# Early loads placed in the order of the work, weights split where they land, and new orders for a recurrence with two MLP stages

## The chip, the cores and the metric

The kernel runs on one core of one Trainium2 chip. The metric is the device time of one execution in microseconds (us). For the kernel before it is 630.59 us, the median of 3 runs (629.99 to 630.98).

## The reference

The inputs are r, k, v, w of shape 4 x 8 x 768 x 48 (batch, heads, time, head dimension), u (8 x 48) and the weights of two dense stages. All are float32. First a linear recurrence with a decay, per batch and head:

```python
for t in range(S):
    cur = np.einsum('bhd,bhe->bhde', u[None] * kt, vt)
    y[:, :, t] = np.einsum('bhd,bhde->bhe', rt, state + cur)
    state = wt[:, :, :, None] * state + np.einsum('bhd,bhe->bhde', kt, vt)
```

Its output, x of shape 4 x 768 x 384, goes through two stages:

```python
h = np.maximum(xt @ w_tok1, 0.0) @ w_tok2          # over time: 768 -> 256 -> 768
u = x + h.transpose(0, 2, 1)
x = u + np.maximum(u @ w_ch1, 0.0) @ w_ch2         # over channels: 384 -> 1536 -> 384
gate = 1.0 / (1.0 + np.exp(-gate_pre))             # gate_pre: causal convolution of x, 5 taps
out = (gate * (x @ w_val)) @ w_out
```

## The kernel before, in words

**Units.** Time is cut into units of 256 steps, three for each of the 4 batches: units s = 0 to 11. One unit holds all 8 heads as 4 pairs. The recurrence inside a unit is solved by halving: on levels m = 1, 2, 4, 8, 16, 32 the products of r with k fill one band of blocks of a matrix `at`, and between two levels r and k are multiplied by the decays of their blocks.

**Words.** The order of everything is written by hand in four strings, PROLOGUE, FIRST, TRIP and TAIL, which `program()` turns into the list PROGRAM. Each engine walks that list and does its own part of every word, so the strings set the order on each engine; semaphores do the rest. A word `name:s` is about unit s (counted from the batch's first): F, the first operands and r times u, on the scalar engine (ACT); W, the first multiplication by the decay (`carry(s, 1)`) and the joined decays (`join_decays`), on the vector engine (DVE); L1 to L32, a level: 64 small products on the tensor engine (PE), then DVE multiplies r and k for the next level (`carry`) and copies the products into `at` (`into_a`; ACT copies those of L16 and L32 for units 0 to 2); T, k turned back by PE and copied by ACT; D, the products for the states; R, the states of the first batch on DVE; A and B, the outputs; Z, the outputs split into a high and a low part. P is one unit's share of the token products. Words `name.j.g` are of the dense stages of the batch before, tile j of 256 steps: G1 and U are the token stage, C1.j.g and C2.j.g the channel stage in six groups g of 256 hidden columns, X its sum, tap, gate, V, M, S and O the gated stage.

**Precision.** Each dense product is made of three, with high and low parts of both operands; so a weight is split once, by word `w:n` for chunk n of 20: ACT rounds the high part, DVE subtracts for the low one (`split_weight`). Chunks are landed in two stages, which are the buffers `gate` and `xf` of later work, in turn (`stage`). A chunk's load therefore waits until the chunk two before it is split.

**Loads.** The SP queue issues them: u, r and k of unit 0 in one transfer, w (the decays) of unit 0, masks, the identity, then units 1 and 2, two chunks and two v, all at once (`load_rk`, `load_w`, `load_v`, `load_weight`); the other loads stand at the words `w:n`, `L16:0`, `W` and `B`.

**PSUM.** Products of levels, T, D and A take three pairs of banks in turn (two from the dense stage on); a block waits until the block that had its pair was read. C1, U, V, O and G1 share a ring of two banks. The output of C1 goes to one of two halves of `hid` (g % 2), which ACT may write again when C2 of two groups before is through (`c2_done`).

Of the kernel before, what the change touches and what calls it, by code (L numbers as in the profile page):

```python
# [48 lines left out]
def slot(par, p):  # L49
# [17 lines left out]
    S.0.0 M.0.1 C1.1.2 S.0.1 C2.1.1 O.0.0 T:1 C1.1.3 C2.1.2 W:2 C1.1.4 D:1 L2:2 C2.1.3 C1.1.5 L4:2 L1:2 C2.1.4
    C2.1.5 X.1.0 U.2.0 L8:2 tap.1.0 C1.2.0 tap.1.1 tap.1.2 gate.1.0 A:1 C1.2.1 B:1 Z:1 V.1.0 tap.1.3 M.1.0
    tap.1.4 gate.1.1 C2.2.0 S.1.0 M.1.1 L16:2 F:3 C1.2.2 S.1.1 L32:2 C2.2.1 O.1.0 T:2 C1.2.3 W:3 C2.2.2 C1.2.4
    D:2 L2:3 C2.2.3 C1.2.5 L4:3 C2.2.4 L8:3 C2.2.5 X.2.0 A:2 L1:3 B:2 Z:2 tap.2.0 tap.2.1 G1.0.0 tap.2.2 tap.2.3  # L70
    G1.0.1 V.2.0 gate.2.0 M.2.0 tap.2.4 gate.2.1 S.2.0 M.2.1 L16:3 S.2.1 O.2.0
"""
TRIP = """
    U.0.0 L32:0 F:1 C1.0.0 C1.0.1 C2.0.0 C1.0.2 T:0 C2.0.1 W:1 C1.0.3 L2:1 D:0 C2.0.2 C1.0.4 C2.0.3 L4:1 L1:1
    C1.0.5 C2.0.4 C2.0.5 X.0.0 L8:1 U.1.0 L16:1 A:0 tap.0.0 C1.1.0 tap.0.1 tap.0.2 C1.1.1 gate.0.0 B:0 Z:0 V.0.0
# [1 line left out]
    D:1 L2:2 O.0.0 C2.1.3 C1.1.5 L4:2 L1:2 C2.1.4 C2.1.5 X.1.0 U.2.0 L8:2 tap.1.0 tap.1.1 C1.2.0 tap.1.2
    gate.1.0 C1.2.1 A:1 L16:2 B:1 Z:1 V.1.0 tap.1.3 M.1.0 tap.1.4 gate.1.1 F:3 C2.2.0 S.1.0 M.1.1 C1.2.2 S.1.1
    L32:2 C2.2.1 O.1.0 T:2 C1.2.3 W:3 C2.2.2 C1.2.4 L2:3 D:2 C1.2.5 C2.2.3 L4:3 L1:3 C2.2.4 L8:3 A:2 C2.2.5
    X.2.0 B:2 Z:2 L16:3 tap.2.0 tap.2.1 G1.0.0 tap.2.2 tap.2.3 G1.0.1 V.2.0 gate.2.0 M.2.0 tap.2.4 gate.2.1  # L80
    S.2.0 M.2.1 S.2.1 O.2.0
"""
TAIL = """
    U.0.0 C1.0.0 C1.0.1 C2.0.0 C1.0.2 C2.0.1 C1.0.3 C2.0.2 C1.0.4 C2.0.3 C1.0.5 C2.0.4 C2.0.5 X.0.0 U.1.0
    tap.0.0 tap.0.1 C1.1.0 C1.1.1 tap.0.2 gate.0.0 tap.0.3 tap.0.4 gate.0.1 V.0.0 M.0.0 C2.1.0 C1.1.2 M.0.1
    C2.1.1 S.0.0 S.0.1 C1.1.3 C2.1.2 C1.1.4 C2.1.3 C1.1.5 C2.1.4 O.0.0 C2.1.5 X.1.0 U.2.0 tap.1.0 tap.1.1 C1.2.0
    tap.1.2 gate.1.0 tap.1.3 C1.2.1 C2.2.0 C1.2.2 tap.1.4 gate.1.1 V.1.0 M.1.0 C2.2.1 M.1.1 S.1.0 S.1.1 C1.2.3
# [1048 lines left out]
```

## Time and profile before

| | |
|---|---|
| median of 3 runs | 630.59 us (629.99 to 630.98) |
| profiled execution | 630.29 us, span 628.5 us |
| PE busy | 591.7 us (94% of the span) |
| DVE busy | 398.3 us (63%) |
| ACT busy | 218.0 us (35%) |
| first product | 10.74 us after the start of the span |
| first C1 block (the dense work is continuous from here) | 91.96 us |

Shares of busy time are means over stages of different kinds: 12 to 90 us are the recurrence of the first batch with small products, 92 to 500 us dense products with the next batches' recurrence between them, the rest the last batch's dense stages. A row that ends in [x <-y] says that the engine was idle for x us before it and what ended that; "issue" means that the profile shows nothing that it waited for.

### The profile page before, as it was taken

To read this page: it belongs to the slowest core of one execution; us is meant where nothing else is said; L and a number is where in the kernel's file an instruction comes from. 1 tells how busy PE (TensorE), PEld (TensorE's weight loads), DVE (VectorE), ACT (ScalarE), POOL (GpSimd) and SP (SyncE) were. 2 spreads that over 40 slices of the span, in tenths; PEclk is the share of its full clock that TensorE was granted. 3 is DMA by queue.
4 is the path that set the end of the run, shared out by engine and by line. 5 is a ranking of instruction groups with operands and counts; after the bars stand their busy time and mean duration, and the time that the engine had idled before them with its cause. 6 is when DMAs were issued, how large, how long until landed. Compare 5 with 4: busy or idle time off the path is not lost.

```text
span 628.5 us, 22739 instructions
## 1 busy us (share of the span) xinstructions
PE 591.7 (94%) x10444; PEld 573.6 (91%) x10444; DVE 398.3 (63%) x672; ACT 218.0 (35%) x407; POOL 40.0 (6%) x67
## 2 busy tenths in 40 slices
PE   3758899999999999999999999999999999999997
PEld 3657799999999899999999999999999999999996
DVE  5987797884784774586584693577484362452626
ACT  4336545235243135125135134225233132221313
POOL 0000000300300200200300200200300200000000
PEclk9999799999999989999999999999999999999999
DMA  8551744031031030103112120003000000000001
GB/s 247 165 161 34 212 133 126 33 86 36 23 87 56 3 86 26 32 4 84 57 34 79 32 86 27 32 3 86 28 4 27 2 25 2 0 2 24 4 1 50
DMA packets 13328, 35.19 MB, mean 56 GB/s; under 512 B 1584, under 2 KB 7984, under 8 KB 11888
## 3 DMA queue, kind: packets, MB, share of 16 engines
q1 hardware_dynamic: 9776, 29.01, 16.1%
q10 hardware_dynamic: 3456, 4.72, 2.1%
q8 instruction: 82, 1.34, 0.9%
q14 instruction: 14, 0.11, 0.1%
HBM read 29.01 MB, written 4.72 MB: 54 GB/s over the span
## 4 chain that ended last, share of the span: by engine, by line
PE 85%; DVE 7%; issue 4%; ACT 2%; DMA 1%; DVEq 0%; SPq 0%; ACTq 0%
PE ps L840 85%; DMA w<-in_w_dram 1%; DVE gate L803 1%; DVE rk L627 1%; DVE rk_next L627 1%; DVE gate_last L803 1%; DVE at_next L686 0%; ACT x2s L475 0%; DVE us L760 0%; DVE wp L627 0%; ACT us L475 0%; DVE h L738 0%; DVE at L686 0%; ACT fk L499 0%; ACT xs L475 0%
## 5 line engine op out<-in xcount | busy, mean ns | idle before, releaser
L840 PE MATMUL ps<-us,ch 128*128 128x256 f32 x1296 | 165.5, 282 | 1.8 <-DVE us L760 1.4
L840 PE MATMUL ps<-hid,ch 128*128 128x256 f32 x1296 | 165.1, 282 | 0.0
L840 PEld LDWEIGHTS ps<-us,ch 128*128 128x128 f32 x1296 | 157.1, 188 | 3.7 <-DVE us L760 2.2
L840 PEld LDWEIGHTS ps<-hid,ch 128*128 128x128 f32 x1296 | 157.1, 188 | 1.0
L738 DVE SCALAR_TENSOR_TENSOR hid<-ps,hid 128x512 fp32r<-128x512 f32 x72 | 49.8, 692 | 149.0 <-ACT hid L571 148.5
L571 ACT ACTIVATE hid<-ps 128x512 fp32r<-128x512 f32 x72 | 42.9, 596 | 158.5 <-PE ps L840 158.4
L840 PE MATMUL ps<-rk 48*64 48x32 f32 (+1 forms) x2240 | 47.3, 243 | 17.4 <-DVE rk L627 12.9
L840 PEld LDWEIGHTS ps<-rk 48*64 48x64 f32 (+1 forms) x2240 | 44.0, 162 | 20.9 <-issue 19.0
L803 DVE SCALAR_TENSOR_TENSOR gate<-xf,cw,gate 128x256 f32<-128x256 f32 x132 | 57.1, 480 | 2.1 <-ACT gate L551 1.2
L627 DVE TENSOR_TENSOR rk<-rk,wp 112x1024 f32<-112x1024 f32 x35 | 43.3, 1236 | 10.1 <-PE ps L840 10.0
L840 PE MATMUL ps<-outw,x2s 128*128 128x384 f32 x198 | 37.6, 340 | 3.0 <-ACT x2s L475 1.7
L840 PE MATMUL ps<-x2s,val 128*128 128x256 f32 x297 | 37.9, 284 | 0.0
L840 PEld LDWEIGHTS ps<-outw,x2s 128*128 128x128 f32 x198 | 33.8, 188 | 4.3 <-DVE gate_last L627 1.2
L840 PEld LDWEIGHTS ps<-x2s,val 128*128 128x128 f32 x297 | 36.5, 191 | 0.3
L686 DVE COPY_PREDICATED at<-masks,ps 128x512 f32<-128x512 uint8 (+1 forms) x36 | 34.0, 944 | 1.4 <-PE ps L840 1.0
L463 POOL TENSOR_TENSOR st<-st,wp 112x192 f32<-112x192 f32 x30 | 18.9, 631 | 250.5 <-ACT ds L475 248.6
L627 DVE TENSOR_TENSOR rk_next<-rk_next,wp 112x1024 f32<-112x1024 f32 x25 | 30.8, 1233 | 5.1 <-PE ps L840 5.1
L840 PE MATMUL ps<-tok,h 128*128 128x256 f32 x216 | 31.4, 289 | 0.6 <-DVE h L738 0.2
L840 PE MATMUL ps<-xs,tok 128*128 128x384 f32 x144 | 30.0, 370 | 0.0
L475 ACT ACTIVATE x2s<-xf 128x512 fp32r<-128x512 f32 (+1 forms) x22 | 10.3, 516 | 55.9 <-DVE xf L781 55.9
L840 PEld LDWEIGHTS ps<-tok,h 128*128 128x128 f32 x216 | 27.3, 189 | 1.7 <-ACT gate L475 1.3
L840 PEld LDWEIGHTS ps<-xs,tok 128*128 128x128 f32 x144 | 28.0, 210 | 0.4
(97 smaller groups left out, 629.2 us busy)
## 6 DMA issues: line engine op xcount, KB each, us to landing
rk<-in_rk_dram SPq DMA_DIRECT2D x7, 896.0 KB, 6.3
w<-in_w_dram SPq DMA_DIRECT2D x12, 448.0 KB, 3.9
vs<-in_v_dram SPq DMA_DIRECT2D x12, 384.0 KB, 6.5
rk_next<-in_rk_dram SPq DMA_DIRECT2D x5, 896.0 KB, 6.2
out_dram<-gate ACTq DMA_DIRECT2D x22, 192.0 KB, 1.9
...
```

The costliest lines, as they stand in the source:

```text
L463: nc.gpsimd.tensor_tensor(new, now, decay[:, :, q].unsqueeze(2).to_broadcast([RD, PAIRS, D]), ALU.mult).then_inc(st_decayed, 1)
L475: return nc.scalar.activation(out, in_, ACT.Copy)
L571: nc.scalar.activation(hid[:, HI, g % 2, :], ps[:, RING + use % 2, :], ACT.Relu)\
L627: return nc.vector.tensor_tensor(out, a, b_, ALU.mult)
L686: nc.vector.copy_predicated(out, may.unsqueeze(1).to_broadcast(list(out.shape)), src)\
L738: return nc.vector.scalar_tensor_tensor(out, bank, 0.0, hi.bitcast(F32), ALU.max, ALU.subtract)
L803: nc.vector.scalar_tensor_tensor(gate3[:, dt, :], xf[:, dt, k:k + TT], cw[:, dt, k:k + 1], gate3[:, dt, :], ALU.mult, ALU.add).then_inc(ta ...
L840: return nc.tensor.matmul(out, lhsT, rhs, start=start, stop=stop, skip_group_check=True, **kw)
```

## The change

1. **Loads as words.** New words r, k, d (decays), v, c (chunk n), i (identity) and q (convolution weights) stand in PROLOGUE and FIRST. SP issues such a load when the products of the last word before it that makes products (L, T, D, A, B) are done.
2. **r and k in two loads** of half the size on the same semaphore; `rk_in` is waited for at 32 a landing.
3. **Weights land in their own place**: chunk n goes to the low half of its final buffer (`raw(n)`), with a semaphore of its own, and is split there. Nothing waits for two stages any more; `gate` and `xf` are free from the start.
4. **u is loaded by ACT's queue**, and the identity later; PE waits for it at T of unit 0 instead of at its start.
5. **W multiplies first**: `carry(s, 1)` ahead of `join_decays(s, 2)`.
6. **New orders** in all four strings. Of them the first line of PROLOGUE and the end of TAIL:

```diff
 PROLOGUE = """
-    F:0 W:0 L2:0 L1:0 F:1 W:1 L4:0 w:0 F:2 L1:1 L2:1 L8:0 L4:1 w:1 W:2 L16:0 L8:1 L2:2 L16:1 w:2 L32:0 w:3 L4:2
...
+    c:0 F:0 W:0 L2:0 r:2 L1:0 F:1 L4:0 k:2 W:1 L8:0 c:1 L2:1 w:0 L1:1 d:2 i:0 L4:1 c:2 F:2 W:2 L16:0 r:3 v:0 c:3
...
 TAIL = """
...
-    C2.2.2 C1.2.4 C2.2.3 C1.2.5 C2.2.4 C2.2.5 X.2.0 tap.2.0 O.1.0 V.2.0 tap.2.1 tap.2.2 gate.2.0 tap.2.3
-    M.2.0 tap.2.4 gate.2.1 S.2.0 M.2.1 S.2.1 O.1.1 O.2.0
+    C1.2.4 C1.2.5 C2.2.4 C2.2.5 X.2.0 tap.2.0 O.1.0 O.1.1 tap.2.1 tap.2.2 tap.2.3 V.2.0 gate.2.0 M.2.0 tap.2.4
+    gate.2.1 S.2.0 M.2.1 S.2.1 O.2.0
```

Where C1 stands ahead of the C2 of two groups before: in TRIP `C1.0.0 F:1 C1.0.1 C1.0.2 C2.0.0` and `C1.1.4 L2:2 D:1 C1.1.5 C2.1.3`; in TAIL twice in each tile, as `C1.0.0 C1.0.1 C1.0.2 C1.0.3 C2.0.0 C2.0.1`.

The code, cut to its core:

```diff
+        with ExitStack() as landing_place:
+            raws = {name: landing_place.enter_context(nc.sbuf_tensor(f"raw_{name}", [P, 2, cols], F32))
+                    for name, cols in (("tok1", S // P * FT), ("tok2", FT // P * S), ("ch1", DT * FC), ("ch2", FC // P * DM))}
...
+        w_in = [sem(f"w_in{n}") for n in range(NW)]
+        def raw(n):
+            name, c0, cols, _ = chunks[n]
+            return raws[name][:, LO, c0:c0 + cols]
...
-            def load_rk(s):
+            def load_rk(s, sides=(0, 1)):
...
-                sp.dma_start(rk_sides[at][0:RD, :], rk[b, i]).then_inc(rk_in[at], 16)
+                for side in sides:
+                    cols = slice(side * PH * CH, (side + 1) * PH * CH)
+                    sp.dma_start(rk_sides[at][0:RD, cols], rk[b, i][:, cols]).then_inc(rk_in[at], 16)
...
             def load_weight(n):
-                need(sp, w_lo[n % 2], n // 2)
-                name, c0, cols, src = chunks[n]
-                sp.dma_start(stage[n % 2][:, 0:cols].rearrange("p (k n) -> p k n", k=src.shape[1]), src)\
-                    .then_inc(w_in[n % 2], 16)
+                if n == LATE_CHUNKS[0]:
+                    sp.wait_ge(y_done, 4 * SUPERS)
+                src = chunks[n][3]
+                sp.dma_start(raw(n).rearrange("p (k n) -> p k n", k=src.shape[1]), src).then_inc(w_in[n], 16)
+            def products_done(s, name):
+                if name == "T":
+                    sp.wait_ge(kt_done, s + 1)
+                elif name == "D":
+                    sp.wait_ge(ds_done, 4 * (s + 1))
+                elif name == "A":
+                    sp.wait_ge(y_half, 4 * (s + 1))
+                elif name == "B":
+                    sp.wait_ge(y_done, 4 * (s + 1))
+                else:
+                    sp.wait_ge(lev_done[int(name[1:])], 4 * (s + 1))
...
+            products = waited = None
             for kind, n, name in PROGRAM:
+                if kind == "att" and name in PAIR_STAGES + ("B",):
+                    products = (n, name)
+                if kind == "load":
+                    if products != waited:
+                        products_done(*products)
+                        waited = products
+                    load(name, n)
...
                 elif name == "W":
+                    carry(s, 1)
                     join_decays(s, 2)
-                    carry(s, 1)
                     join_decays(s, 4)
```

**The start of SP's queue**, before (rk is r and k, gate and xf here are the two landing stages):

```order
L416 DMA ut<-in_u_dram 112x4
L395 DMA rk<-in_rk_dram 112x2048
L402 DMA w<-in_w_dram 112x1024
L419 DMA masks<-in_mask_dram 128x1792
L420 DMA ident<-in_ident_dram 128x128
L395 DMA rk<-in_rk_dram 112x2048
L402 DMA w<-in_w_dram 112x1024
L413 DMA gate<-in_moe_w_tok_dram 128x3x256
L395 DMA rk<-in_rk_dram 112x2048
L402 DMA w<-in_w_dram 112x1024
L408 DMA vs<-in_v_dram 128x768
L413 DMA xf<-in_moe_w_tok_dram 128x3x256
```

and in the changed kernel:

```order
L411 DMA rk<-in_rk_dram 112x1024 x2
L418 DMA w<-in_w_dram 112x1024
L461 DMA masks<-in_mask_dram 128x1792
L411 DMA rk<-in_rk_dram 112x1024 x2
L418 DMA w<-in_w_dram 112x1024
L430 DMA raw_tok<-in_moe_w_tok_dram 128x3x256
L411 DMA rk<-in_rk_dram 112x1024 [waits lev_done2]
L411 DMA rk<-in_rk_dram 112x1024 [waits lev_done4]
L430 DMA raw_tok<-in_moe_w_tok_dram 128x3x256 [waits lev_done8]
L418 DMA w<-in_w_dram 112x1024 [waits lev_done1]
```

Unit 2's r, k and decays and the second chunk now stand behind products; u has left the queue.

**The start of DVE**, behind five memsets, before (w is the decays, wp the joined decays):

```order
L627 TENSOR_TENSOR wp<-w 112x512
L627 TENSOR_TENSOR rk<-rk,w 112x2x512
L627 TENSOR_TENSOR wp<-wp 112x256
L627 TENSOR_TENSOR rk<-rk,wp 112x2x256x2
L627 TENSOR_TENSOR wp<-wp 112x128
```

and in the changed kernel:

```order
L660 TENSOR_TENSOR rk<-rk,w 112x2x512
L660 TENSOR_TENSOR wp<-w 112x512
L660 TENSOR_TENSOR wp<-wp 112x256
L660 TENSOR_TENSOR rk<-rk,wp 112x2x256x2
L660 TENSOR_TENSOR wp<-wp 112x128
```

The multiplication that the first products take has moved ahead of the first join.

**The end of PE**, before (C2.2.5, O.1.0, V.2.0, O.1.1, O.2.0 are the last):

```order
L840 MATMUL ps<-us,ch 128x256 x18
L840 MATMUL ps<-hid,ch 128x256 x36
L840 MATMUL ps<-outw,x2s 128x384 x9
L840 MATMUL ps<-x_last,val 128x256 x27
L840 MATMUL ps<-outw,x2s 128x384 x9
L840 MATMUL ps<-outw,x_last 128x384 x18
```

and in the changed kernel:

```order
L869 MATMUL ps<-us,ch 128x256 x36
L869 MATMUL ps<-hid,ch 128x256 x36
L869 MATMUL ps<-outw,x2s 128x384 x18
L869 MATMUL ps<-x_last,val 128x256 x27
L869 MATMUL ps<-outw,x_last 128x384 x18
```

O.1.1 has moved from behind V.2.0 to ahead of it; two C1 blocks stand together ahead of the last two C2.

## Rows read from the trace of the kernel before

**Rows 1.** Busy time by stretch: length, PE busy (products), other engines, granted clock, DMA share, GB/s.

```profile
12.80:51.30 38.50, 27.32 (x927) 25.89 (x924) 34.08 (x45) 14.17 (x26) 0.00 (x0) 1.00 0.55 160
51.30:92.00 40.70, 35.40 (x1127) 32.76 (x1117) 33.41 (x79) 24.69 (x44) 0.00 (x0) 0.92 0.46 134
...
92.00:609.00 517.00, 511.60 (x8243) 1.00 0.13 38
...
69.80:76.50 6.70, 5.82 (x93) 0.51 0.99 288
```

The first two rows show PE, PE's weight loads, DVE, ACT and POOL; the last two PE alone.

**Rows 2.** Timeline of PE: start, length, what, idle time before and its end.

```profile
10.74 1.93 PE L840 MATMUL ps<-rk 48*64 48x32 f32 x64 [10.74 <-DVE rk L627]
...
19.76 1.22 PE L840 MATMUL ps<-fk 48*64 48x64 f32 x33 [2.72 <-issue]
...
41.00 2.61 PE L840 MATMUL ps<-rk 48*32 48x32 f32 x102 [2.88 <-issue]
...
46.36 1.24 PE L840 MATMUL ps<-fk 48*64 48x64 f32 x36 [1.98 <-issue]
...
73.00 4.07 PE L840 MATMUL ps<-xs,tok 128*128 128x384 f32 x12
...
80.31 2.39 PE L840 MATMUL ps<-xs,tok 128*128 128x384 f32 x12
...
91.96 4.56 PE L840 MATMUL ps<-us,ch 128*128 128x256 f32 x36 [0.17 <-issue]
```

**Rows 3.** DMA queues from 17 to 18 us: packets, MB, share of 16 engines.

```profile
q1 hardware_dynamic: 60, 0.25, 88.2%
q8 instruction: 1, 0.02, 7.4%
```

**Rows 4.** Waits of DVE, 12.8 to 51.3 us, then 51.3 to 92: total, times, longest.

```profile
DVE rk L627 <- PE ps L840: 4.0, 4, 1.9
DVE tok L633 <- ACT tok L475: 1.2, 2, 0.9
DVE at L686 <- PE ps L840: 1.0, 1, 1.0
...
DVE ch L633 <- ACT ch L475: 4.3, 3, 2.3
```

**Rows 5.** Timeline of DVE, unit 0's first join and multiplication.

```profile
8.77 0.69 DVE L627 TENSOR_TENSOR wp<-w 112x512 f32<-112x512 f32 x1 [2.76 <-DMA w<-in_w_dram]
9.38 1.22 DVE L627 TENSOR_TENSOR rk<-rk,w 112x1024 f32<-112x1024 f32 x1
```

**Rows 6.** Timeline of SP's queue: issue time and length.

```profile
0.73 0.38 SPq L416 DMA_DIRECT2D ut<-in_u_dram  x1
...
1.63 0.42 SPq L402 DMA_DIRECT2D w<-in_w_dram  x1
```

**Rows 7.** DMA issues of the decays: count, KB each, median us to landing.

```profile
w<-in_w_dram SPq DMA_DIRECT2D x12, 448.0 KB, 3.9
```

**Rows 8.** Busy time of ACT by stretch; the second holds unit 3's operands and one split.

```profile
51.00:61.00 10.00, 9.16 (x18) 1.00 0.16 43
...
67.90:71.40 3.50, 3.50 (x8) 0.79 0.63 196
```

**Rows 9.** Timeline of ACT: Z of unit 0.

```profile
67.23 0.79 ACT L475 ACTIVATE xs<-ps 128x768 fp32r<-128x768 f32 x1
```

**Rows 10.** Timeline of PE at the end: V.2.0, O.1.1, O.2.0.

```profile
615.36 3.82 PE L840 MATMUL ps<-x_last,val 128*128 128x256 f32 x27
620.22 1.86 PE L840 MATMUL ps<-outw,x2s 128*128 128x384 f32 x9 [1.04 <-DVE gate_last L627]
622.07 3.42 PE L840 MATMUL ps<-outw,x_last 128*128 128x384 f32 x18
```

**Rows 11.** The page's groups: the hidden layer's output on ACT and DVE, mean ns.

```profile
L738 DVE SCALAR_TENSOR_TENSOR hid<-ps,hid 128x512 fp32r<-128x512 f32 x72 | 49.8, 692 | 149.0 <-ACT hid L571 148.5
L571 ACT ACTIVATE hid<-ps 128x512 fp32r<-128x512 f32 x72 | 42.9, 596 | 158.5 <-PE ps L840 158.4
```

More of the change, by code:

```diff
@@ L62 @@
+    c:7 c:8 v:2 w:4 D:1 R:1 w:5 A:0 B:0 F:3 w:6 w:7 w:8 A:1 c:9 B:1 Z:0 r:4 D:2 R:2 q:0 v:3 Z:1 L1:3 P:0 c:10 k:4
+    W:3 w:9 w:10 A:2 B:2 Z:2 L2:3 P:1 L4:3 P:2 G1.0.0 G1.0.1 c:11 c:13 c:12 L8:3 F:4
 """
 FIRST = """
-    L8:0 w:11 U.0.0 w:12 L16:0 F:1 C1.0.0 w:13 C1.0.1 w:14 L32:0 C2.0.0 w:15 C1.0.2 T:0 w:16 C2.0.1 C2.0.2 W:1
-    C1.0.3 w:17 D:0 L2:1 C1.0.4 C2.0.3 w:18 L4:1 L1:1 C1.0.5 C2.0.4 w:19 C2.0.5 X.0.0 L8:1 U.1.0 L16:1 tap.0.0
-    A:0 C1.1.0 tap.0.1 tap.0.2 gate.0.0 C1.1.1 B:0 C2.1.0 Z:0 V.0.0 tap.0.3 M.0.0 F:2 tap.0.4 L32:1 gate.0.1
@@ L67 @@
[L67 to L71, printed above, removed]
+    U.0.0 w:11 L16:0 c:14 w:12 C1.0.0 C1.0.1 c:15 w:13 L32:0 w:14 w:15 w:16 c:16 C2.0.0 C2.0.1 C1.0.2 W:1 T:0 C1.0.3
@@ new lines @@
+    L2:1 D:0 c:17 c:18 C2.0.2 w:17 w:18 C1.0.4 c:19 L4:1 L1:1 w:19 C2.0.3 C1.0.5 C2.0.4 C2.0.5 X.0.0 L8:1 U.1.0 A:0
+    tap.0.0 tap.0.1 tap.0.2 L16:1 C1.1.0 B:0 Z:0 C1.1.1 tap.0.3 gate.0.0 tap.0.4 gate.0.1 C2.1.0 V.0.0 M.0.0 M.0.1
+    L32:1 C1.1.2 S.0.0 C2.1.1 T:1 S.0.1 O.0.0 F:2 C2.1.2 W:2 C1.1.3 D:1 L2:2 C2.1.3 C1.1.4 C1.1.5 L1:2 L4:2 C2.1.4
+    C2.1.5 X.1.0 tap.1.0 U.2.0 tap.1.1 tap.1.2 L8:2 A:1 C1.2.0 C1.2.1 tap.1.3 gate.1.0 tap.1.4 gate.1.1 B:1 Z:1
+    V.1.0 M.1.0 C2.2.0 F:3 L16:2 M.1.1 S.1.0 C2.2.1 S.1.1 C1.2.2 L32:2 O.1.0 T:2 C1.2.3 C2.2.2 C2.2.3 W:3 L2:3
@@ L72 @@
+    C1.2.4 C1.2.5 D:2 L4:3 C2.2.4 L8:3 C2.2.5 X.2.0 A:2 B:2 Z:2 tap.2.0 L1:3 tap.2.1 G1.0.0 tap.2.2 tap.2.3 G1.0.1
+    V.2.0 gate.2.0 M.2.0 tap.2.4 S.2.0 gate.2.1 M.2.1 S.2.1 L16:3 O.2.0
 """
 TRIP = """
-    U.0.0 L32:0 F:1 C1.0.0 C1.0.1 C2.0.0 C1.0.2 T:0 C2.0.1 W:1 C1.0.3 L2:1 D:0 C2.0.2 C1.0.4 C2.0.3 L4:1 L1:1
-    C1.0.5 C2.0.4 C2.0.5 X.0.0 L8:1 U.1.0 L16:1 A:0 tap.0.0 C1.1.0 tap.0.1 tap.0.2 C1.1.1 gate.0.0 B:0 Z:0 V.0.0
-    tap.0.3 M.0.0 tap.0.4 gate.0.1 F:2 C2.1.0 S.0.0 M.0.1 C1.1.2 S.0.1 L32:1 C2.1.1 C1.1.3 T:1 C2.1.2 W:2 C1.1.4
@@ L77 @@
[L77 to L81, printed above, removed]
+    U.0.0 L32:0 C1.0.0 F:1 C1.0.1 C1.0.2 C2.0.0 W:1 T:0 C2.0.1 C1.0.3 C2.0.2 L2:1 D:0 C2.0.3 C1.0.4 C1.0.5 L4:1 L1:1
@@ new lines @@
+    C2.0.4 C2.0.5 X.0.0 tap.0.0 L8:1 U.1.0 tap.0.1 L16:1 A:0 C1.1.0 C1.1.1 C2.1.0 tap.0.2 gate.0.0 V.0.0 B:0 tap.0.3
+    tap.0.4 M.0.0 gate.0.1 Z:0 L32:1 C1.1.2 M.0.1 F:2 C2.1.1 C2.1.2 S.0.0 W:2 C1.1.3 T:1 C1.1.4 L2:2 D:1 C1.1.5
+    C2.1.3 S.0.1 C2.1.4 L1:2 L4:2 O.0.0 C2.1.5 X.1.0 U.2.0 L8:2 A:1 tap.1.0 tap.1.1 tap.1.2 C1.2.0 L16:2 B:1 tap.1.3
+    C2.2.0 gate.1.0 tap.1.4 C1.2.1 C1.2.2 Z:1 V.1.0 M.1.0 S.1.0 gate.1.1 M.1.1 S.1.1 C2.2.1 L32:2 F:3 O.1.0 W:3
+    C2.2.2 T:2 C1.2.3 D:2 L2:3 C1.2.4 C2.2.3 L4:3 C2.2.4 L1:3 L8:3 C1.2.5 A:2 C2.2.5 X.2.0 B:2 Z:2 tap.2.0 L16:3
@@ L82 @@
+    tap.2.1 G1.0.0 tap.2.2 tap.2.3 G1.0.1 gate.2.0 V.2.0 M.2.0 tap.2.4 S.2.0 gate.2.1 M.2.1 S.2.1 O.2.0
 """
 TAIL = """
[L84 to L87, printed above, removed]
@@ L106, in program @@
                         out.append(("weight", int(n), None))
+                elif name in LOADS:
+                    out.append(("load", int(n), name))
                 elif s < NS:
@@ L279, in build @@
         x2s = sb("x2s", [P, 2, DT, TT], F32R)
+        with ExitStack() as landing_place:
+            for name in ("val", "out"):
+                raws[name] = landing_place.enter_context(nc.sbuf_tensor(f"raw_{name}", [P, 2, DT * DM], F32))
         def x2_of(b, j):
@@ L620, in _ @@
                     att(n, name)
-                else:
+                elif kind == "dense":
                     dense(n, *name)
@@ L833, in _ @@
                     att(n, name)
-                else:
+                elif kind == "dense":
                     dense(n, *name)
```

78 lines of the change are left out of this document (35 added, 43 removed).

## The prediction

> **What bounds the kernel now.** I read the busy time by stretch first [rows 1]. From 92 to 609 us the tensor engine (PE) is busy 511.6 of 517 us: there a change can win at most 5.4 us, and only by taking waits away. Before that PE stands 38.5 - 27.3 = 11.2 us of 12.8 to 51.3 and 5.3 us of 51.3 to 92, and the first product starts only at 10.74 [rows 2]. So the change is decided ahead of 92 us, with a remainder in the last 15 us.
>
> Who sets the pace there? The vector engine (DVE) is busy 34.1 of 38.5 us, then 33.4 of 40.7 [rows 1]. PE's own stops have two kinds [rows 2]. The one before 10.74 waits for DVE. The ones before 19.76, 41.00 and 46.36 are marked "issue" and stand inside a block of 64 like products that waits for nothing between its first and its last. For these I looked at the DMA by windows of one us. Beside each of them lies one packet of 16 KB on the queue of kind "instruction"; for the first it is at 17 to 18 us, while the loads' queue fills 88% of the DMA engines [rows 3]. I read it so: PE runs out of instructions, and their next piece comes late because loads are under way. DVE then waits for PE: its waits from 12.8 to 51.3 are 4.0 us on PE for the decays' products, 1.0 on PE for a copy and 1.2 on the scalar engine (ACT) for weight splits [rows 4]. The 1.9 us of these at 12.79 are the first round of products and stay; 4.3 us are left.
>
> The granted clock reads 1.00 nearly everywhere; only in 69.8 to 76.5 us it is 0.51, the level of 1.2 GHz [rows 1]. There the 12 products of P:0 take 4.07 us; 12 like them, at 80.31, take 2.39 [rows 2]. Blocks of the first 60 us I cost at their own durations (1.93 us for 64 at 10.74), whatever clock they had.
>
> **The change, part by part.**
>
> *Start.* W:0 now multiplies the decay into r and k first and joins decays after. The join took 8.77 to 9.38 [rows 5], so the first products can start 0.61 us earlier. The load of u leaves SP's queue: its 0.38 us issue stood ahead of everything [rows 6]. But r and k are now two issues, so w of unit 0, for which DVE waits, is issued as late as before, at 1.63; only the bytes ahead of it start 0.44 us earlier. I take 0.3 of that (between 0 and 0.44). ACT issues u while it waits for r and k anyway: free, and 0.4 us if that cover were gone. Term: **-0.9** (-0.6 to -1.05). First product near 9.8.
>
> *Paced loads and the order up to unit 2's L8.* Before, thirteen transfers were issued within the first 7 us; now eight stand ahead of the first wait (r and k of two units, two decays, the masks, one chunk), and the rest wait for products. I walked DVE's and PE's new orders by hand, each step with the duration that it has in the timeline of before. From the first wait on, DVE has the same work as in 12.79 to 51.3 less one split (w:3 moved behind): 34.1 - 0.9 = 33.2 us. It starts at 11.8, and nearly each turn finds its products done: the products of L4:1 are done at 24.9 and wanted at 26.3, of L16:0 at 26.5 and 30.4, of L2:2 at 31.4 and 34.5, of L16:1 at 34.9 and 38.0, of L32:0 at 39.1 and 41.2. It ends at 45.7, with 0.7 us of waits. Before, it stood at 51.3 less that split, 50.4. The 4.7 us between contain the 0.9 of the start: term **-3.8**. Its ends: -4.3 (all the waits go) and 0 (the stops stay). What covers the late loads: unit 2's decays are now issued after L1:1, at 22.6 in my walk, and land 3.9 us later [rows 7], at 26.5, for a turn at 28.3. The slack is 1.8 us; if the landing took twice as long, 2.1 us would be lost.
>
> Here the page "Runtime: NRT & Kernel Launch" of the Trainium skill, section "Instruction fetch mechanics", speaks against the change: instructions come in 16 KiB blocks by a DMA that is, it says, mostly hidden. The packet size agrees with the trace; the stops inside blocks do not. By that rule the pacing would win nothing, which is the second rival.
>
> *51.3 to 92 us.* Here ACT is busy 9.2 of the first 10 us [rows 8]. In the new order the chunks 3 and 4 are split after unit 0's keys are turned back, and unit 3's operands (F:3) and a further split stand ahead of Z:0. F:3 and one split are 3.5 us of ACT [rows 8], two splits 1.7 more: 5.2 us that were done elsewhere. The walk ends ACT's Z:0 at 66.4; before it ran from 67.23 to 68.02 [rows 9], so this is only 1.6 us earlier; but behind it F:3 is already done, so that L1:3 need not wait for it, and P:0 and Z:2 follow 4 us earlier than before. C1.0.0, the start of the dense stretch, comes out at 87.3 against 91.96, as early as the two terms above make it. Term: **0** between +3.1 (Z:0's 1.6 is all that is left) and -1.7 (P:0 at 2.39 instead of 4.07 [rows 2]).
>
> *Dense stretch, 92 to 609.* r and k as two loads, weights in their own place, and the new orders add no products. SP has one more issue per unit, while it waits most of the time: free. Chunk 16 is loaded only after unit 3's L32, and ACT stands until it has landed: by the walk it is back 9.5 us after C1.0.0 begins, and next needed at 11.8. If the cover fails, a microsecond or two. Term: **0**, between -2 of the 5.4 us [rows 1] and +2.
>
> *Tail.* O.1.1 moves ahead of V.2.0. Now PE stands 1.04 us after V.2.0, before O.1.1 [rows 10]. With O.1.1's 1.86 us ahead, V.2.0 runs from 617.1 to 620.9 and the last O.2.0 starts when ACT has made the gate's high half, near 621.1, instead of 622.07; its second half is ready at 622.2, before PE asks at 623.4. Term: **-0.9** (-1.1 to +0.2).
>
> Sum: -0.9 - 3.8 + 0 + 0 - 0.9 = -5.6. The profiled execution took 630.29 us (its span of 628.5 and 1.79 around it); that gives 624.7. The median shown, 630.59, is 0.3 above it, so I forecast **625.0**. Bounds of the terms together: 617 to 634; they will hardly all fall on one side.
>
> **The rivals.**
>
> *ACT becomes the bound.* Z:0 and what hangs on it are only 1.6 us earlier, and the tail gives 0.9: 630.6 - 2.5 = 628.1. For it: ACT at 92% [rows 8]. Against: F:3, for which PE waited behind Z:0, is done by then.
>
> *The stops stay.* If they do not come from loads, only the start and the tail are left: 630.6 - 1.8 = 628.8. For it: the stop before 46.36 is 1.98 us long with a single chunk's load just ahead of it. Against: 17.0 to 19.8, one of the two longest, lies where loads fill the DMA [rows 2, 3].
>
> *More than that.* The denser PE work after 40 us keeps the clock at 2.4 GHz through P:0 (-1.7) and half of the 7.3 us that DVE waits from 51.3 to 92 [rows 1], 4.3 of them for ACT's splits [rows 4], goes too: 625.0 - 5.3 = 619.7. Against: those waits are for ACT, which gets no less work.
>
> *Slower: the hidden layer's two buffers.* In TRIP and TAIL the block C1.j.g now stands ahead of C2.j.(g-2) at ten places (four in the two trips, six in the tail), so ACT may not write its output until that C2 is through. If PE then waits for ACT and DVE, each place costs 0.60 + 0.69 = 1.29 us [rows 11]: all ten 12.9 us, 637.9; from six on the kernel is slower than before. Against: between such a C1 and its own C2 stand two other blocks, over 4 us of PE work, and the ring's other bank is free.
>
> *The pacing turns against itself.* Loads come late for DVE or ACT in several places (2.1 us each as above): three such places leave no change. A rule of the Trainium skill, page "DMA: Bandwidth & Descriptors", section "Rules for kernel authors", says to issue a load early and wait for it late, which the change does the other way round. No row of the kernel before shows a load that waited for products at the start.
>
> **How the numbers follow.** Forecast 0.50, ACT bound 0.16, stops stay 0.12, more 0.10, two buffers 0.06, pacing against itself 0.06. A measurement of this kernel tells 0.2%, 1.3 us, from no change. The first and fourth are faster, the second and third for three parts in four: 0.82 faster, 0.10 same, 0.08 slower. The range leaves out the slower cases, part of the pacing and the far end of "more": 619.5 to 629.6.
>
> **What would show it.** Right: the first product near 9.8; no "issue" stop over 1 us from 12 to 46; DVE's waits in the same work down from 4.3 to about 0.7; unit 2's L8 copied into a by 46; C1.0.0 at 86 to 89; the same 512 us of PE work from there to C2.2.5, with no new wait; O.2.0 right behind V.2.0. Wrong: stops of 2 us inside blocks although the DMA is light; DVE waiting on a load of w or r; PE standing before C2 blocks in the tail; a granted clock of 0.50 for longer than the 6.7 us of now [rows 1].

## The result, and the profile after

The changed kernel took **623.45 us** (median of 4 runs, 622.55 to 624.20) beside 630.46 us of the kernel before (4 runs, 629.99 to 630.98): ratio 0.9885, 95% interval 0.9853 to 0.9918, faster by about 7 us. Its profiled execution has a span of 621.7 us against 628.5.

The span is cut at four places that both kernels have: the first product; unit 0's first states on DVE (R:0, the COPY st<-ds); the first C1 block (C1.0.0); O.1.0 of the last batch. The next columns are the stretches between, and the last is what the page calls "issue", summed over PE's stops ahead of C1.0.0.

| | first product | R:0 | C1.0.0 | C1.0.0 to O.1.0 | O.1.0 to PE's end | PE's "issue" ahead of C1.0.0 |
|---|---|---|---|---|---|---|
| before | 10.74 | 56.86 | 91.96 | 521.60 | 11.93 | 12.58 |
| after | 9.30 | 53.94 | 89.11 | 518.75 | 10.92 | 7.26 |

So of 6.7 us of PE's end, 2.85 were won ahead of C1.0.0, 2.85 in the dense stretch and 1.0 in the tail. The start answers to [rows 2] and [rows 5]. Timelines of PE and DVE of the kernel after (start, length, what, idle before and its end):

```profile
9.30 1.93 PE L869 MATMUL ps<-rk 48*64 48x32 f32 x64 [9.30 <-DVE rk L660]
```

```profile
7.93 1.23 DVE L660 TENSOR_TENSOR rk<-rk,w 112x1024 f32<-112x1024 f32 x1 [1.92 <-DMA w<-in_w_dram]
...
11.35 1.23 DVE L660 TENSOR_TENSOR rk<-rk,wp 112x1024 f32<-112x1024 f32 x1 [1.14 <-PE ps L869]
...
43.95 2.10 DVE L717 COPY_PREDICATED at<-masks,ps 128x512 f32<-128x512 uint8 x2
...
48.04 1.23 DVE L660 TENSOR_TENSOR rk<-rk,wp 112x1024 f32<-112x1024 f32 x1 [2.00 <-PE ps L869]
```

The multiplication of r and k is now the first thing behind w, and DVE has w 0.84 us earlier than in [rows 5]. The copies that end unit 2's L8 are done at 46.05, near the walk's 45.7.

PE's stops on the way there and behind it, against the 2.72, 2.88 and 1.98 us of [rows 2] (timeline of PE, after):

```profile
26.13 3.84 PE L869 MATMUL ps<-rk 48*64 48x32 f32 x127 [0.78 <-issue]
30.36 1.28 PE L869 MATMUL ps<-rk 48*64 48x32 f32 x37 [0.39 <-issue]
...
37.13 2.29 PE L869 MATMUL ps<-rk 48*64 48x32 f32 x102 [1.04 <-issue]
...
41.30 1.27 PE L869 MATMUL ps<-rk 48*64 48x32 f32 x37 [0.49 <-issue]
...
57.85 0.32 PE L869 MATMUL ps<-vs,at 64*64 64x48 f32 x4
61.32 0.98 PE L869 MATMUL ps<-vs,at 64*64 64x48 f32 x26 [3.15 <-issue]
...
66.77 1.18 PE L869 MATMUL ps<-vs,rk 64*48 64x48 f32 x48
...
69.38 1.34 PE L869 MATMUL ps<-fk 48*64 48x64 f32 x38 [0.58 <-issue]
70.66 3.90 PE L869 MATMUL ps<-xs,tok 128*128 128x384 f32 x12
```

Up to 46 us the stops are short. They lie at the same distance in the program: 127 products stand between the end of one and the beginning of the next (127; 37 + 64 + 26; 102 + 25). Before, 102 + 25 products stood in the same way between the stops that end at 41.00 and 46.36. The long stop is now at 58 us, in the block B:0. Chunks c:5 to c:8 are loaded ahead of it (SP's queue, then DMA queues from 58 to 59 us, packets, MB, share):

```profile
49.04 6.80 SPq L430 DMA_DIRECT2D raw_ch<-in_moe_w_ch_dram  x4
```

```profile
q1 hardware_dynamic: 90, 0.23, 57.6%
q8 instruction: 1, 0.02, 6.7%
```

Not every stop marked "issue" is one for instructions. The 2.15 us ahead of the first product of D:1 at 60.34 in the kernel before, and the 0.83 ahead of 55.84 after, stand at the start of a block, with no packet on any queue beside the first; both end when ACT has copied unit 1's turned keys, which D:1 reads (58.23 + 2.02 = 60.25; 53.73 + half of 4.04 = 55.75). Timelines of PE and of ACT, before:

```profile
60.34 1.57 PE L840 MATMUL ps<-vs,rk 64*48 64x48 f32 x63 [2.15 <-issue]
```

```profile
58.23 2.02 ACT L475 ACTIVATE rk<-ps 64x384 f32<-64x384 f32 x4 [0.39 <-PE ps L840]
```

So the last column holds 2.15 us of waiting for ACT in before, and in the runs below 2.15 in e2, e3 and e4, and 0.66 to 1.12 in e5, e6, e9 and e10.

After the stop at 58 us PE runs at the lower level, for twice as long as in [rows 1] (windows of after: length, PE busy, granted clock, DMA share, GB/s):

```profile
60.30:74.00 13.70, 12.04 (x302) 0.50 0.55 162
```

0.50 is 1.2 GHz. Before, D:2's 48 products still ran ahead of the fall, in 0.76 us (timeline of PE, before); here they take 1.18:

```profile
69.23 0.76 PE L840 MATMUL ps<-vs,rk 64*48 64x48 f32 x48 [0.20 <-DVE xs L726]
70.87 2.20 PE L840 MATMUL ps<-fk 48*64 48x64 f32 x64 [0.88 <-ACT fk L499]
```

The record of the granted clock begins only with its first rise, at 53.6 us in after and 63.1 in before; a window ahead of it reads 1.00 because nothing is recorded. The durations there are those of the lower level: eight products of one kind took 1.75 us ahead of the rise and 0.96 behind it (timeline of PE, after), and two such blocks in a row took 3.25 us in e9 without a record and in e10 at a recorded 0.50:

```profile
51.88 1.75 PE L869 MATMUL ps<-ident,rk 112*128 112x112 f32 x8
54.05 0.96 PE L869 MATMUL ps<-ident,rk 112*128 112x112 f32 x8 [0.41 <-DVE rk L660]
```

So the 1.00 of [rows 1] for 12.8 to 51.3 us is no reading of the clock.

DVE's waits, of 11.8 to 46.05 and of 46.05 to 89.1, against [rows 4] (after):

```profile
DVE rk L660 <- PE ps L869: 2.4, 3, 1.1
...
DVE ch L666 <- ACT ch L510: 3.2, 3, 2.1
DVE rk L660 <- PE ps L869: 2.0, 1, 2.0
DVE st L734 <- ACT ds L510: 1.9, 1, 1.9
DVE tok L666 <- ACT tok L510: 1.3, 1, 1.3
```

No row names a load, but one of the three waits for ch, 0.9 us at 77.19, goes back to one: ACT itself stood 5.9 us for chunk 10, which SP had issued at 70.79. PE's waits from C1.0.0 to 606 us, and its tail, which answers to [rows 10] (waits, then timeline of PE, after):

```profile
PE ps L869 <- ACT x2s L510: 1.6, 2, 0.8
PE ps L869 <- DVE us L791: 1.4, 3, 0.5
PE ps L869 <- issue: 0.7, 1, 0.7
PE ps L869 <- ACT rk L510: 0.2, 1, 0.2
```

```profile
607.86 3.29 PE L869 MATMUL ps<-outw,x2s 128*128 128x384 f32 x18
610.99 3.38 PE L869 MATMUL ps<-x_last,val 128*128 128x256 f32 x27
615.34 3.44 PE L869 MATMUL ps<-outw,x_last 128*128 128x384 f32 x18 [0.96 <-ACT x_last L510]
```

### The profile page after: what moved, and what is told of

It is laid out like the page before. It is cut to its first block, busy times and chain, and to the rows that moved or that the text cites. A ratio compares the mean times of both kernels' runs of the same rounds, so it can differ in the third digit from the quotient of the medians.

```text
span 621.7 us, 22746 instructions
## 1 busy us (share of the span) xinstructions
PE 591.0 (95%) x10444; PEld 574.4 (92%) x10444; DVE 400.8 (64%) x672; ACT 218.2 (35%) x407; POOL 38.5 (6%) x67
## 3 DMA queue, kind: packets, MB, share of 16 engines
q8 instruction: 82, 1.34, 0.9%
## 4 chain that ended last, share of the span: by engine, by line
PE 87%; DVE 5%; issue 3%; ACT 2%; DMA 2%; SPq 0%; DVEq 0%; ACTq 0%
PE ps L869 87%; DVE rk L660 2%; DMA rk_next<-in_rk_dram 1%; DMA w<-in_w_dram 1%; DVE at L717 1%; DVE gate_last L832 1%; ACT rk L510 1%; DVE wp L660 0%; ACT at L510 0%; DVE us L791 0%; ACT us L510 0%; ACT gate L510 0%; ACT fk L532 0%; ACT x2s L510 0%; SPq L411 0%
## 5 line engine op out<-in xcount | busy, mean ns | idle before, releaser
L869 PE MATMUL ps<-us,ch 128*128 128x256 f32 x1296 | 163.3, 283 | 1.4 <-DVE us L791 1.4
L869 PE MATMUL ps<-hid,ch 128*128 128x256 f32 x1296 | 163.0, 282 | 0.0
L498 POOL TENSOR_TENSOR st<-st,wp 112x192 f32<-112x192 f32 x30 | 16.5, 550 | 250.9 <-ACT ds L510 249.0
L717 DVE COPY_PREDICATED at_next<-masks,ps 128x512 f32<-128x512 uint8 (+1 forms) x30 | 27.5, 916 | 2.7 <-PE ps L869 2.7
L869 PE MATMUL ps<-xs,tok 128*128 128x384 f32 x144 | 28.3, 355 | 0.0
L869 PEld LDWEIGHTS ps<-xs,tok 128*128 128x128 f32 x144 | 26.3, 199 | 0.4
```

The costliest lines, as they stand in the source:

```text
L498: nc.gpsimd.tensor_tensor(new, now, decay[:, :, q].unsqueeze(2).to_broadcast([RD, PAIRS, D]), ALU.mult).then_inc(st_decayed, 1)
L717: nc.vector.copy_predicated(out, may.unsqueeze(1).to_broadcast(list(out.shape)), src)\
L869: return nc.tensor.matmul(out, lhsT, rhs, start=start, stop=stop, skip_group_check=True, **kw)
```

## The experiments

All were timed against the kernel before on their own chip; there it took 631.0 to 631.2 us. "Ratio" is to it, with the 95% interval. The profiles give the same marks as above:

| | first product | R:0 | C1.0.0 | C1.0.0 to O.1.0 | tail | "issue" ahead of C1.0.0 | median us | ratio |
|---|---|---|---|---|---|---|---|---|
| e1_unpaced | 10.51 | 61.22 | 97.43 | 518.19 | 10.91 | 12.84 | 630.54 | 0.9991 (0.9953 to 1.0029) |
| e2_start | 9.05 | 55.13 | 93.69 | 519.48 | 11.91 | 13.23 | 628.59 | 0.9958 (0.9930 to 0.9985) |
| e3_old_orders | 9.78 | 54.30 | 91.15 | 521.42 | 11.93 | 7.85 | 628.51 | 0.9946 (0.9925 to 0.9967) |
| e4_trip_tail | 10.16 | 55.16 | 90.93 | 519.57 | 10.89 | 12.23 | 626.22 | 0.9925 (0.9888 to 0.9962) |
| e5_moved_chunks | 10.46 | 54.05 | 89.49 | 517.87 | 10.92 | 3.64 | 621.01 | 0.9850 (0.9818 to 0.9882) |
| e6_old_trip_tail | 9.56 | 53.15 | 88.19 | 519.29 | 11.90 | 4.53 | 623.93 | 0.9892 (0.9860 to 0.9923) |
| e7_old_start | 10.42 | 53.88 | 87.69 | 518.12 | 10.90 | 3.11 | 622.90 | 0.9870 (0.9840 to 0.9900) |
| e8_one_rk | 10.26 | 53.86 | 89.37 | 518.01 | 10.90 | 2.25 | 622.40 | 0.9863 (0.9831 to 0.9894) |
| e9_six_chunks | 9.76 | 53.36 | 88.33 | 517.91 | 10.87 | 1.77 | 621.73 | 0.9862 (0.9827 to 0.9897) |
| e10_six_old_start | 10.84 | 54.29 | 88.66 | 518.48 | 10.87 | 3.87 | 622.80 | 0.9875 (0.9849 to 0.9901) |
| e11_again (the change itself) | 9.90 | 55.42 | 89.28 | 517.92 | 10.92 | 6.07 | 622.76 | 0.9867 (0.9839 to 0.9896) |

The marks up to C1.0.0 differ by one or two us from one execution to the next; the two columns behind it repeat far better. Each profile shows one execution: in e2 (630.23), e5 (623.09) and e8 (623.06) it was the slowest of its kernel, in e7 (621.46) the fastest.

**e1_unpaced**: the load words stay where they are, but wait for no products.

```
-                    if products != waited:
-                        products_done(*products)
-                        waited = products
```

> The changed kernel, but SP issues the early loads as soon as data allows, without waiting for the products placed ahead of them; nothing else differs. Theory (loads delay PE's pieces of instructions, pacing takes those stops away): stops marked issue of 1.5 to 3 us inside blocks return at about 16 and 21 us, DVE waits 2 us more in all ahead of 46 us, and the kernel takes 625 to 628 us, 2 to 4 more than the changed kernel's 623.45. Rival (the pacing is worth nothing, the gain is the start and the order of the words): 622.5 to 624.3, with stops no longer than in the changed kernel.

Without the waits nothing is left of the gain: 630.54, some 7 us behind the change by the two ratios, more than expected. The early loads are on their way at once (DMA from 12 to 20 us of this run), chunk 3 takes 16.6 us to land where it takes 5.1 us in the change, and two of PE's stops are the longest of all (timeline of PE):

```profile
q1 hardware_dynamic: 1033, 2.02, 103.8%
...
raw_tok<-in_moe_w_tok_dram SPq DMA_DIRECT2D x1, 384.0 KB, 16.6
```

```profile
28.12 1.23 PE L866 MATMUL ps<-fk 48*64 48x64 f32 x34 [4.36 <-issue]
...
36.02 3.63 PE L866 MATMUL ps<-rk 48*64 48x32 f32 x127 [4.25 <-issue]
```

So loads beside a packet of instructions do lengthen the stop: the packet that ends the 4.36 us begins 1.8 us after PE has stopped, while in e5, where no load is near, it begins 1.2 us before. But e1 is no picture of the kernel before. There a chunk waited for its landing stage; here nine chunks go out within 25 us, and R:0 comes at 61.22, 4.4 us later than before. So the 7 us are the price of these loads unpaced, not what pacing gained over before.

This run is also the case of issuing early and waiting late, which the rule on the Trainium skill's page "DMA: Bandwidth & Descriptors" (section "Rules for kernel authors") asks for. Here it is the slower way, by these 7 us.

**e2_start**: the kernel before with the start alone (u from ACT's queue; carry ahead of the first join).

```
-            sp.dma_start(ut[0:RD, :], u).then_inc(u_in, 16)
+            act.dma_start(ut[0:RD, :], u).then_inc(u_in, 16)
...
+                    carry(s, 1)
                     join_decays(s, 2)
-                    carry(s, 1)
```

> The kernel before with the start alone: W multiplies ahead of the join, u on ACT's queue, the identity waited for at T. Theory: the first products start 0.8 to 1.4 us earlier than 10.74, but DVE sets the pace behind them only in part, so 629.0 to 629.8 us (0.7 to 1.4 less than the kernel before). Rival (the start is hidden by the stops that follow it, since the next piece of instructions still arrives at the same time): 630.2 to 630.8, with the stop at 17 us longer by what the start won.

First product at 9.05, but C1.0.0 at 93.69, later than in the kernel before; the time is 0.2 to 0.7% shorter all the same. The profile is that of the slowest of six executions, so it can't place the gain. The theory's 629.0 to 629.8 was missed on the low side, and the rival's longer stop did not come: the one at 17 us is 2.15 us, not longer than 2.72.

**e3_old_orders**: the change with the four orders of the kernel before, the load words behind the products they follow now.

```
-    c:0 F:0 W:0 L2:0 r:2 L1:0 F:1 L4:0 k:2 W:1 L8:0 c:1 ...
+    c:0 F:0 W:0 L2:0 r:2 L1:0 F:1 W:1 L4:0 k:2 w:0 F:2 ...
```

> The changed kernel with the four orders of the kernel before; the load words stand behind the same products as in the changed kernel. Theory (pacing and start carry the stretch up to unit 2's L8): C1.0.0 begins within 1.5 us of the changed kernel's 89.11, and with the old dense orders and tail the kernel takes 625.5 to 627.5. Rival (the new order of the words carries it): C1.0.0 at 90.5 or later, 627.5 to 629.5 us.

Paced loads with old orders give 628.51, against e11_again's 622.76: the new orders are worth some 5 us by the two ratios; by the marks 3.5 lie in the dense stretch, 1.0 in the tail and 1.9 ahead of C1.0.0. That is the rival: C1.0.0 later than 90.5 and 627.5 to 629.5 us. The stops (7.85) are near the change's, against 13.23 in e2, the start alone with old orders and unpaced loads. Yet the times of e2 and e3 are alike, 628.59 and 628.51: that pacing alone shortens the kernel with the old orders is not shown.

**e4_trip_tail** and **e6_old_trip_tail**: the kernel before with the new TRIP and TAIL, and the change with the old ones.

```
-    U.0.0 C1.0.0 C1.0.1 C2.0.0 C1.0.2 C2.0.1 C1.0.3 ...
+    U.0.0 C1.0.0 C1.0.1 C1.0.2 C1.0.3 C2.0.0 C2.0.1 ...
```

> The kernel before with the new TRIP and TAIL alone. Theory: nothing ahead of 217 us changes, the dense stretch of batches 1 to 3 keeps its time, the tail wins 0.9 to 1.0: 629.2 to 629.8 us. Rival (C1 ahead of its C2 makes PE wait, or on the contrary the new order takes waits out of the trips): 631 or more, or 628 or less.

> The changed kernel with the orders TRIP and TAIL of the kernel before; the other parts stay. Theory (TRIP and TAIL are worth what the run of the kernel before with the new TRIP and TAIL gained, and add to the rest): the tail from O.1.0's first product to PE's end 11.9 instead of 10.92, the two trips between C1.0.0 and O.1.0 1.5 to 2.5 us longer than 518.75 in all, C1.0.0 within 0.5 us of 89.11; 625.5 to 627 against 623.45. Rival (the dense stretch got shorter because the loop finds its weights and its first unit in another state after the new PROLOGUE and FIRST): dense stretch within 0.7 us of 518.75, and only the tail's 1.0 lost, 624.2 to 624.8.

The tail is 10.87 to 10.92 in every profile with the new TAIL and 11.90 to 11.93 with the old: 1.0 us. The dense stretch is 517.9 to 518.8 in all kernels with the three new orders FIRST, TRIP and TAIL, and 519.5 to 521.6 with all three old; PE's waits in it are 3.4 to 4.0 us against 4.4 to 5.7. With one half new it lies between, 519.3 in e6 and 519.6 in e4, but e4 is no shorter there than e2 with all old orders (519.48): how the gain splits is not shown. PE waited at no C2 block in e4: the two buffers of the hidden layer never decided. e4's theory missed: 626.22 is below the rival's 628, some 5 us less than the kernel before (2.4 to 7.1 by the interval); its profile is 4.1 us shorter, 1.5 of them a lowered clock at 220 us that only before's shows. e6's time is 623.93, 1.2 us behind e11_again with overlapping intervals, less than the 2 to 3.5 expected, and its dense stretch is within 0.7 us of 518.75: nearest to the rival.

**e5_moved_chunks**: four loads moved from 49 to 60 us to 34 to 44.

```
-    L16:1 L4:2 L32:0 L8:2 k:3 L1:2 ... L32:1 c:5 w:3 ... R:0 c:6 T:1 T:2 c:7 c:8
+    L16:1 c:5 L4:2 c:6 L32:0 c:7 L8:2 k:3 c:8 L1:2 ... L32:1 w:3 ... R:0 T:1 T:2
```

> The changed kernel with only the places of four loads changed: ch1's chunks c:5 to c:8, which were issued from 49.04 on and moved until 60 us, stand behind L16:1, L4:2, L32:0 and L8:2, and so move between about 34 and 44 us, where the queues are nearly empty now. Theory (the 3.15 us stop inside B:0 at 58 us is a packet of instructions that came behind those chunks, and the fall of the granted clock to 0.50 from 60.3 to 74 us follows from that stop): the stop at 58 shrinks to under 1.2 us, the clock stays at 1.00 through P:0 (70.66, 3.90 us now, 2.4 us then) or falls for less time, C1.0.0 starts 2 to 4 us earlier than 89.11, and the time is 619.5 to 621.7 against 623.45 of the changed kernel. What it may cost: a stop of up to 1.5 us more between 34 and 48, where the chunks now pass. First rival (the clock falls there whatever the loads do, since the state and output products are short and DVE and ACT set the pace): the stop shrinks but 0.50 stays from about 60 to 74, C1.0.0 within 1 us of 89.1, 622.5 to 624. Second rival (a packet takes its time without loads too): the stop of 3 us stays at 58 to 61 and nothing moves.

The stop shrank by half, with no load at all beside it. DMA queues from 56 to 59 us of e5, and PE's timeline:

```profile
q8 instruction: 1, 0.02, 2.7%
q14 instruction: 1, 0.01, 0.8%
```

```profile
60.13 0.61 PE L869 MATMUL ps<-vs,at 64*64 64x48 f32 x26 [1.51 <-issue]
...
62.38 1.11 PE L869 MATMUL ps<-vs,at 64*64 64x48 f32 x32 [1.11 <-DVE st L734]
```

But the clock fell all the same, at 61.1 us, and of the 1.64 us saved 1.11 came back at once as a wait for DVE's states. C1.0.0 did not move: by the profile the first rival. The median of 621.01 lies in the theory's range, though, and the profiled execution was the slowest of five (the others 620.68 to 621.59). So it is shown for this execution only that C1.0.0 did not follow the stop, and that a stop half as long went with the same fall.

**e7_old_start**: the change with e2_start's edit undone.

> The changed kernel with the start of the kernel before: u is SP's first load again instead of ACT's, and the first join of the decays stands ahead of carry and waits for w, instead of the other way round. Theory: w lands about 0.8 us later and the join of 0.6 us stands in front of the first into_a: the first product at 10.5 to 10.8 instead of 9.30, and nothing behind it takes this up, since DVE sets the pace up to 46 us; C1.0.0 1.2 to 1.5 us behind 89.11 and 624.6 to 625.0. Rival (the instructions' packets and the paced loads set the time from 15 us on, whenever the first product comes): first product at 10.6, but C1.0.0 within 0.5 us of 89.1, and 623.2 to 624.0.

The first product came 1.1 us later, the first states at 53.88 as in the change, and the time is that of the change: the rival. C1.0.0 at 87.69 is outside both, and the profile shows what differed (timeline of PE, then a window):

```profile
69.44 0.81 PE L870 MATMUL ps<-fk 48*64 48x64 f32 x38 [1.25 <-issue]
70.17 2.35 PE L870 MATMUL ps<-xs,tok 128*128 128x384 f32 x12
```

```profile
68.00:75.00 7.00, 5.58 (x204) 1.00 0.80 236
```

Here the clock was back at 68 us. The same 38 products took 0.81 us instead of 1.34, P:0 2.35 instead of 3.90. The stop in B:0 was shorter too, 1.86 us.

**e8_one_rk**: one load for r and k, at r's place.

> The changed kernel with r and k in one load: each word r moves both halves, the word k only keeps its wait, and first_operands waits for one load instead of two. So 229 KB of k move at r's place, 5 to 10 us earlier for units 2, 3 and 4. Theory (two loads only spread the transfer, and there is room): PE's stops up to 46 us change by under 1 us in all, C1.0.0 within 1 us of 89.11, 623 to 624.3. Rival (the second half of 229 KB in one burst stands in front of a packet of instructions, as the unpaced loads do): one or two of the stops between 15 and 46 us grow to over 1.5 us each, and C1.0.0 comes 1.5 to 3 us later, 625 to 626.5.

No difference that counts: 622.40, just below the theory's 623 to 624.3 and near e11_again's 622.76; no stop between 12 and 46 us. r and k in two loads is worth nothing that can be measured.

**e9_six_chunks**, **e10_six_old_start** and **e11_again**: e5 with c:9 and c:10 loaded early too; that with the old start; the change unaltered.

```
-    L8:2 k:3 c:8 L1:2 T:0 L16:2 d:3 ... A:1 c:9 B:1 ... P:0 c:10 k:4
+    L8:2 k:3 c:8 L1:2 c:9 T:0 c:10 L16:2 d:3 ... A:1 B:1 ... P:0 k:4
```

> The kernel of e5_moved_chunks with two more loads moved: c:9 and c:10, issued at 65 and 70.8 us in the changed kernel, stand behind L1:2 and T:0 and move between about 44 and 50 us. In e5 the stop at 58 to 60 us shrank from 3.15 to 1.51 us and C1.0.0 came no earlier (89.49), since a second stop ended at 69.51 whatever the first did, and P:0 behind it ran at the clock of 0.50 (4.17 us). Theory (the second stop too is a packet of instructions behind loads, c:9 among them, and it is this one that P:0 starts from): no stop over 0.4 us at 68 to 70, P:0 starts at 69.0 to 69.9, C1.0.0 at 88.2 to 88.9 if the clock stays low through P:0 and at 86.8 to 87.4 if it is back; 619.5 to 621.0. Rival (the second stop is set by r:4 and v:3, or by how long a packet takes after the first stop, or D:2's states on DVE at 68.4 would hold the next step in any case): C1.0.0 within 0.5 us of 89.4, 620.5 to 622.

> e9_six_chunks with the start of the kernel before (u on SP first, the first join ahead of carry, as in e7_old_start). Theory (the start is worth nothing by the time unit 0's first states come, as e7 showed: first product 1.1 us later, first states at 53.88 against 53.94): the same time as e9_six_chunks within 0.6 us. Rival (e7's earlier C1.0.0 at 87.69 was the old start's doing, which shifts the products against the packets of instructions): 1 to 2 us faster than e9, C1.0.0 near 87.5. Second rival (the start is worth what it gives at the first product): 1 us slower than e9.

> The changed kernel unaltered, on the chip of the two others, so that they and the earlier variants can be set against it. Its profile shows how much of the stretch up to C1.0.0 differs from one execution to the next: the first product between 9.3 and 10.5, stops of 0 to 3 us in all between 12 and 46 us, first states at 53 to 54, the stop at 58 to 61 us again (1.3 to 3.2 us), C1.0.0 at 87.7 to 89.5 by whether the clock is back at P:0; from there to the last product 529.0 to 529.7 as before. 621 to 624.

In e9 both stops are gone, and P:0 started 1.3 us earlier than in after, as expected (timeline of PE, e9):

```profile
67.45 1.98 PE L869 MATMUL ps<-fk 48*64 48x64 f32 x64 [0.20 <-DVE xs L757]
69.36 4.21 PE L869 MATMUL ps<-xs,tok 128*128 128x384 f32 x12
```

C1.0.0 came at 88.33, within the expected 88.2 to 88.9; the median of 621.73 is above the expected 619.5 to 621.0. With the old start (e10) the median is 1.07 us longer, with overlapping runs: nearest to the second rival, but not settled. The unaltered change ran in 622.76 on that chip; e9's median is 1.0 us below it, e5's 1.75, but their intervals overlap with it. They are the best versions found, not shown to be faster. In e11_again one stop of 3.78 us ended at 34 us although the loads are paced (0 to 3 us in all were expected): pacing makes these stops rarer, it does not exclude them.

The parts do not add up. Alone, the start gives 0.4% (e2) and TRIP with TAIL 0.75% (e4), together all of the change's 1.15%. Taken out of the change they cost 0.03% (e7) and 0.25% (e6) against e11_again, while the waits cost 1.2% (e1) and the four orders 0.8% (e3). The intervals are 0.2 to 0.4% to each side. So it is shown that neither the waits nor the new orders can be left out; how the 7 us divide among the parts is not.

## Why the prediction was right, and where a step failed

The forecast of 625.0 is 1.55 us above the result, within its range of 619.5 to 629.6, and "faster" held by its own measure of 1.3 us. Part of that nearness is luck: a gain of 2.85 us in the dense stretch, which it had at 0, made up for 1.5 us given back before it. (Its terms' bounds add up to 620.4 and 635.3 around 625.0, not to 617 and 634, and its chance of "faster" to 0.81; the range used neither.) By its terms, from the two profiles:

- *Start*, forecast -0.9: the first product came 1.44 us earlier in this execution. Over all kernels the mean is 9.84 with the new start (nine profiles, 9.05 to 10.51) and 10.54 with the old (four, 10.16 to 10.84), so 0.7 is nearer. That it reaches the end is not shown: e7_old_start lost nothing, e10 perhaps 1 us. The step took a saving at the first product to be one at C1.0.0.
- *Paced loads up to unit 2's L8*, forecast -3.8: its end came at 46.05 instead of 45.7, so -2.9 beside the start's 1.44. Right in mechanism: without the waits the stops are back (e1_unpaced: 11.0 us from 12 to 46, against 2.7 in after), and in e5 to e10, all with the new PROLOGUE and paced loads, no stop stood between 12 and 46 us. In the same work DVE's waits fell from 4.3 to 1.3 us (the 2.4 less the 1.14 of the first round at 11.35), where the walk had 0.7; in e5, e8 and e9, with no stops, they are 0.4. How much of the term the new order of the words brings and how much the pacing is not shown.
- *51.3 to 92 us*, forecast 0: gave back 1.5 us (4.35 were won at the end of L8, 2.85 at C1.0.0). This is the step that failed. It said that behind Z:0 "P:0 and Z:2 follow 4 us earlier than before". Its first half held: Z:0 came 2.37 us earlier (64.86 against [rows 9]), and F:3 was done by 62.75, so that L1:3 did not wait for it. But P:0 started only 2.34 us earlier: from Z:0 to P:0 took 5.80 us, as before (5.77), where the walk had some 3.4 (65.6 to 69.0). The chain that ended last shows why (start, length, what; before, then after):

```profile
67.23 0.79 ACT xs L475
68.02 1.07 ACT fk L475
69.09 1.65 ACT fk L499 x4
...
70.87 4.42 PE ps L840 x64
```

```profile
58.16 3.15 issue
61.32 3.67 PE ps L869 x116
...
65.03 3.78 PE ps L869 x138
68.81 0.58 issue
69.38 5.65 PE ps L869 x68
```

  Before, it ran over ACT, from Z:0 through F:3 to L1:3. With F:3 out of the way it runs over PE alone, which has no wait but the two stops. B:1, D:2 and L1:3, which stand between Z:0 and P:0, ran at 1.2 GHz there; the walk had costed them at durations from before, where the clock fell just ahead of L1:3. That a granted clock of 0.50 for longer than 6.7 us would speak against the forecast stood in its own list. e7 shows a part of the price: with the clock back at 68 us P:0 began 0.49 us earlier than in after and ended 2.04 earlier, and C1.0.0 came 1.42 earlier, the rest going into a wait for DVE. R:0 says that the loss began before: it came 2.92 us earlier, not 4.35, but the new order also puts one multiplication of 1.2 us more ahead of it, and DVE waited 2.0 us for PE at 48.04; that part stays open.
- *Dense stretch*, forecast 0: won 2.85 us, past the term's bound of -2. Some 1.5 of it belong to the profile of before alone, where the granted clock was 0.50 from 220.1 to 223.5 us and 36 token products took 8.15 us against 6.62, which no other old-order profile shows. The other 1.3, within the bounds, are mostly waits gone, 5.1 us in sum before and 3.9 after. The step took new orders to be neutral where they bring no products; PE's few waits there moved too.
- *Tail*, forecast -0.9: -1.0, and right in mechanism: the last O.2.0 starts when ACT has made the gate's high half, as the step said (timeline of ACT, before, then after):

```profile
620.26 0.63 ACT L475 ACTIVATE x_last<-gate_last 128x512 fp32r<-128x512 f32 x1 [0.94 <-DVE gate_last L627]
```

```profile
614.56 0.63 ACT L510 ACTIVATE x_last<-gate_last 128x512 fp32r<-128x512 f32 x1 [0.94 <-DVE gate_last L660]
```

  Before, the half was ready at 620.89 while PE still had O.1.1 to do, and O.2.0 began at 622.07, 8.51 us after O.1.0; after, it was ready at 615.19 and O.2.0 began at 615.34, 7.48 us after. Only PE's wait ahead of O.2.0 was mis-sized: 0.96 us instead of 0.2, since V.2.0 ended sooner than walked (6.5 us after O.1.0 instead of 7.3).

The rivals: ACT did not become the bound; on the stretch where it was feared, the chain left it. (DVE's waits for ACT's splits up to C1.0.0 were 5.5 us before and 4.5 after.) The stops did not stay. For that rival the rule on the Trainium skill's page "Runtime: NRT & Kernel Launch" (section "Instruction fetch mechanics") stood, by which the fetch is mostly hidden. The runs agree with it from 92 us on, where one stop of 0.7 us is left, and not ahead of that: without the waits for ACT ahead of D:1, 10.1 to 12.8 us of stops in the four profiles with unpaced loads, 1.1 to 6.4 in the nine with paced ones. The two buffers of the hidden layer made PE wait nowhere (e4). The pacing's own danger showed at chunk 10: ACT stood 5.9 us for it up to 76.32, DVE then 0.9 us for its split, and PE 0.23 us at 80.40 for the multiplication behind that. In e9 and e10, which load it earlier, ACT does not stand there.
